# Another order of the first outputs, their copies and the gate counts in a fused attention and two-MoE kernel

### What is the reference?

```python
x = c @ slot_out                      # 3072 x 384, from 32 slots
skip_score = x @ w_skip
do_compute = skip_score > 0
out = x.copy()
xc = x[do_compute]
logits = xc @ w_gate
e_idx = np.argmax(logits, axis=1)
...
for e in range(E):
    mask = e_idx == e
    ...
    h = np.maximum(xc[mask] @ w1[e], 0.0)
    y[mask] = gate_w[mask, None] * (h @ w2[e])
out[do_compute] = xc + y
```

### Which lines change?

The places of the first outputs, of their copies and of the small steps between them are changed on all engines. VectorE copies tiles 8, 12, 16, 19 and 20 (8, 13, 19 and 22 before), and does `route(1)` ahead of its first copy. In `find_mixed` the mask `mixed` is made before the signs; `offsets` signals twice. `count` moves from the second products to right behind `columns_of_g`, into bank 7, with `take_count`, `count_items` and GpSimd's steps. The load of w2 waits for the second part of w1 instead of the first. ScalarE makes the high part of hidden group g+3 behind its scaled tile and not ahead of it. The stores keep their sizes: eleven of two tiles and two of one.

```diff
--- before.py
+++ after.py
@@ -54,10 +54,8 @@
     U_COUNT = 12
     RL_REP, KEEP = 12, 8
     U_EARLY, RL_EARLY, RL_EVERY = 5, 10, 3
-    U_G, U_ROWS, U_PICK = (7, 9, 11), 13, 18
-    COUNTED = 3
     RT = TILES // 2
-    STORES = TILES // 2 + 1
+    STORES = (2,) * (TILES // 2 - 1) + (1, 1)
     assert C == P and B == GE == REP == P // SLOTS and HALVES == 2 and FT == 2 * REP and LANES * SIDES == SLOTS
 
     spot = [(nc.sbuf_base + 31) // 32 * 32]
@@ -350,7 +348,7 @@
 
         def by_scalar(u):
 
-            return u not in (8, 13, 19, 22)
+            return u not in (8, 12, 16, 19, 20)
 
         n_scalar = sum(by_scalar(u) for u in range(TILES))
 
@@ -390,8 +388,8 @@
         guess_ps = bank[4][0:1, 2 * P:2 * P + E]
         SMALL = 440
         sums_ps, off_ps = bank[4][:, SMALL:SMALL + FT], bank[4][:, SMALL + FT:SMALL + 2 * FT]
-        total_ps = bank[4][0:1, SMALL + 2 * FT:SMALL + 2 * FT + REP]
-        count_ps = bank[5][0:1, 0:TILES * E]
+        total_ps = bank[7][0:1, NF - REP:NF]
+        count_ps = bank[7][0:1, NF - REP - TILES * E:NF - REP]
         norms_ps = bank[5][:, NF - FT:NF]
         gt_ps = bank[6][:, 0:FJ].rearrange("p (o s) -> p o s", s=SLOTS)
         m_part_ps, m_ps = bank[5][:, 0:DM], bank[5][:, 0:DM]
@@ -580,7 +578,7 @@
                 w2b_e = w2b.rearrange("e (j h p) d -> e h p j d", h=2, p=P)[bass.ds(e, 1)].squeeze(0)
                 for k in range(KD):
                     sp.dma_start(w1e[:, k], w1b_e[k]).then_inc(w1e_in[k], 16)
-                sp.wait_ge(w1e_in[0], fixed(ne * 16 + 16))
+                sp.wait_ge(w1e_in[1], fixed(ne * 16 + 16))
                 for h in range(2):
                     sp.dma_start(wx[:, h * REP:(h + 1) * REP], w2b_e[h]).then_inc(wx_in[h], 16)
 
@@ -599,15 +597,14 @@
             sp.wait_ge(first_known, 1)
             sp.wait_ge(so_done, 1)
             load_expert(load_first_expert(sp), 0)
-            for u in range(0, TILES, 2):
-                for w in (u, u + 1):
+            u = 0
+            for size in STORES:
+                for w in range(u, u + size):
                     sp.wait_ge(*((y_pool, evacuated[w][1]) if by_pool(w) else evacuated[w]))
-                    if u == TILES - 2:
-                        store(w, 1)
-                if u < TILES - 2:
-                    store(u, 2)
+                store(u, size)
+                u += size
             ni = routed_work(sp, expert, item)
-            sp.wait_ge(stored, fixed(ni * (16 * TILES) - 16 * (TILES - STORES)))
+            sp.wait_ge(stored, fixed(ni * (16 * TILES) - 16 * (TILES - len(STORES))))
             sp.sem_inc(finished, 1)
 
         @block.gpsimd
@@ -731,6 +728,11 @@
             pool.tensor_tensor(lin[:], gts[:, :, 0:SLOTS], bcast(positive[:], 2, SLOTS), ALU.mult).then_inc(lin_ready, 1)
             pool.wait_ge(gate_sum, 5)
             pool.tensor_tensor(gate[:], routed[:], bcast(rs1[:], 2, E), ALU.mult).then_inc(gate_ready, 1)
+            pool.wait_ge(near_ready, 1)
+            settle(pool.tensor_scalar(exp_any[:], near[:], 0.5, None, ALU.is_gt))
+            settle(pool.tensor_tensor(exp_any[:], exp_any[:], closed[:], ALU.mult))
+            settle(pool.tensor_tensor(exp_index[:], exp_any[:], index[:], ALU.mult))
+            pool.tensor_scalar(exp_flag[:, 0:E], exp_any[:], 0.5, None, ALU.is_gt).then_inc(indexed, 1)
             pool.wait_ge(x2_dve, TILES - n_scalar)
             pool.wait_ge(x2_act, n_scalar)
             for u in range(TILES):
@@ -738,12 +740,6 @@
                     n = evacuated[u][1]
                     pool.wait_ge(y_act, n)
                     pool.tensor_tensor(x2[:, u, :], x2[:, u, :], yg[(n - 1) % 4][:], ALU.add).then_inc(y_pool, 1)
-                if u == COUNTED * GT + GT - 1:
-                    pool.wait_ge(near_ready, 1)
-                    settle(pool.tensor_scalar(exp_any[:], near[:], 0.5, None, ALU.is_gt))
-                    settle(pool.tensor_tensor(exp_any[:], exp_any[:], closed[:], ALU.mult))
-                    settle(pool.tensor_tensor(exp_index[:], exp_any[:], index[:], ALU.mult))
-                    pool.tensor_scalar(exp_flag[:, 0:E], exp_any[:], 0.5, None, ALU.is_gt).then_inc(indexed, 1)
 
         @block.vector
         def _(dve):
@@ -986,9 +982,8 @@
 
             by_vector = [u for u in range(TILES) if not by_scalar(u)]
             route(0)
+            route(1)
             take_x2(by_vector[0])
-            route(1)
-            take_x2(by_vector[1])
 
             def take_count():
 
@@ -1007,13 +1002,16 @@
                 dve.tensor_scalar(positive[:], sums_ps, 0.0, None, ALU.is_gt).then_inc(positive_ready, 1)
                 found_next(dve.tensor_copy(g_sum[:], sums_ps), at + 1)
                 found_next(dve.tensor_tensor(g_mean2[:], g_sum[:], g_sum[:], ALU.mult), at + 2)
+                dve.wait_ge(stats_done, 2 * ne + 2)
+                dve.scalar_tensor_tensor(out=mixed[:], in0=norms_ps, scalar=1e-30, in1=g_mean2[:], op0=ALU.add, op1=ALU.is_ge).then_inc(row_ready, 1)
                 dve.wait_ge(positive_ready, ne + 1)
                 dve.tensor_scalar(gts[:, :, SLOTS:GW], positive[:].unsqueeze(2), -2.0, 1.0, ALU.mult, ALU.add).then_inc(sign_ready, 1)
-                dve.wait_ge(stats_done, 2 * ne + 2)
-                dve.scalar_tensor_tensor(out=mixed[:], in0=norms_ps, scalar=1e-30, in1=g_mean2[:], op0=ALU.add, op1=ALU.is_ge).then_inc(row_ready, 1)
+
+            def rank_mixed(ne):
+
                 dve.wait_ge(row_ready, ne + 1)
-                dve.wait_ge(off_done, ne + 1)
-                found_next(dve.scalar_tensor_tensor(out=rank1[:], in0=mixed[:], scalar=0.5, in1=off_ps, op0=ALU.mult, op1=ALU.add), at + 3)
+                dve.wait_ge(off_done, 2 * ne + 1)
+                found_next(dve.scalar_tensor_tensor(out=rank1[:], in0=mixed[:], scalar=0.5, in1=off_ps, op0=ALU.mult, op1=ALU.add), ne * FOUND + 3)
 
             def pick_next(n):
 
@@ -1027,6 +1025,7 @@
 
             def most_mixed(ne):
 
+                dve.wait_ge(off_done, 2 * ne + 2)
                 found_next(dve.tensor_reduce(most[:], total_ps, AX, ALU.max), ne * FOUND + 4)
 
             def count_items(ne, extra):
@@ -1070,18 +1069,23 @@
             dve.wait_ge(room_set, 7)
             dve.wait_ge(sel_set, 4 + REP)
             find_mixed(0)
+            rank_mixed(0)
             pick_next(0)
-            most_mixed(0)
             dve.wait_ge(gate_sum, 4)
             dve.reciprocal(rs1[:], rs1[:]).then_inc(gate_sum, 1)
-            take_g_part(0)
+            take_x2(by_vector[1])
+            most_mixed(0)
+            take_count()
+            count_items(0, 0.0)
             pick_over(0)
             take_x2(by_vector[2])
+            take_g_part(0)
+            take_x2(by_vector[3])
             low_of_g(0)
-            take_x2(by_vector[3])
+            take_x2(by_vector[4])
+            low_of_m(0)
+            low_of_h(0, 0)
             low_of_w(0)
-            low_of_h(0, 0)
-            low_of_m(0)
             low_of_h(1, 0)
             dve.wait_ge(gate_of_ready, 1)
             dve.wait_ge(x2_act, n_scalar)
@@ -1091,9 +1095,6 @@
                         add_y(u, 0, y_dve)
                     if u == g * GT + 1 and g + 2 < GROUPS:
                         low_of_h(g + 2, 0)
-                if g == COUNTED:
-                    take_count()
-                    count_items(0, 0.0)
             dve.wait_ge(indexed, 1)
             link(dve.tensor_reduce(last_index[:], exp_index[:], AX, ALU.max))
             dve.tensor_copy(past_expert[:], last_index[:]).then_inc(table_ready, 1)
@@ -1103,6 +1104,7 @@
 
             def expert(e, ne, ni):
                 find_mixed(ne)
+                rank_mixed(ne)
                 dve.wait_ge(columns_ready, ne + 1)
                 dve.tensor_tensor(lin[:], gts[:, :, 0:SLOTS], bcast(positive[:], 2, SLOTS), ALU.mult).then_inc(lin_ready, 1)
                 low_of_m(ne)
@@ -1116,7 +1118,7 @@
                 low_of_g(ni)
                 low_of_w(ni)
                 dve.wait_ge(gate_of_ready, 1)
-                dve.wait_ge(stored, ni * (16 * TILES) - 16 * (TILES - STORES))
+                dve.wait_ge(stored, ni * (16 * TILES) - 16 * (TILES - len(STORES)))
                 for g in range(GROUPS):
                     low_of_h(g, ni)
                     for u in range(g * GT, (g + 1) * GT):
@@ -1302,22 +1304,21 @@
                     act.wait_ge(y_pool, n - 4)
                 act.activation(yg[(n - 1) % 4][:], bank[u % GT][:, 0:DM], ACT.Copy, scale=gate_of[:, u:u + 1]).then_inc(y_act, 1)
 
-            copies_of_x2(0, U_G[1])
+            copies_of_x2(0, 8)
             act.wait_ge(route_shift, 2)
             act.activation(ra[:], ra[:], ACT.Exp).then_inc(route_exp, 1)
-            copies_of_x2(U_G[1], U_G[2])
+            rows_of_g(0)
+            copies_of_x2(8, 15)
+            linear_part(0)
             act.wait_ge(first_known, 1)
             e_first = load_first_expert(act)
-            rows_of_g(0)
-            copies_of_x2(U_G[2], U_PICK)
```

(39 more changed lines are left out.)

### What did one profiled run look like?

The page is one execution under the profiler, slowest core; times in us unless marked ns, Lnnn a source line. Parts: engine busy times, 40 slices in busy tenths (PEclk is TensorE's granted clock), DMA queues, the critical chain, the costliest instruction groups (busy, mean ns, idle before and its releaser), DMA issues.

```text
span 214.5 us, 6654 instructions
## 1 busy us (share of the span) xinstructions
PE 196.2 (91%) x2593; PEld 145.4 (68%) x2594; DVE 152.0 (71%) x375; ACT 62.7 (29%) x145; POOL 81.0 (38%) x132
## 2 busy tenths in 40 slices
PE   6998999999999999999999999998999997849980
PEld 6987777888888878788877764434355844338770
DVE  3859999879779887988797643785371654248791
ACT  0311223133222222322322461142031472463410
POOL 2259936644645454664230300376020022001350
PEclk9999999999999999999999999999999999799997
DMA  5999989989787989789959999999300492002886
GB/s 139 271 247 238 285 226 318 234 268 262 246 257 202 312 207 276 202 269 281 311 170 395 409 359 428 429 431 420 151 3 0 176 333 80 0 2 73 288 315 214
DMA packets 22737, 52.17 MB, mean 243 GB/s; under 512 B 4656, under 2 KB 14384, under 8 KB 21680
## 3 DMA queue, kind: packets, MB, share of 16 engines
q1 hardware_dynamic: 19248, 46.47, 65.3%
q10 hardware_dynamic: 3456, 5.25, 9.0%
HBM read 46.99 MB, written 4.72 MB: 241 GB/s over the span
## 4 chain that ended last, share of the span: by engine, by line
PE 73%; DVE 11%; issue 4%; SPq 3%; DMA 3%; ACT 2%; DVEq 0%; ACTq 0%
PE ps L1443 11%; PE ps L1385 9%; PE ps L1466 6%; PE ps L1405 6%; PE ps L1594 5%; PE ps L1613 5%; PE ps L1474 4%; PE ps L1455 4%; PE ps L1419 3%; DMA raw<-rT 3%; DVE x L1067 3%; PE ps L1484 2%; PE ps L1675 2%; SPq L479 2%; PE ps L1531 2%
## 5 line engine op out<-in xcount | busy, mean ns | idle before, releaser
L646 POOL TENSOR_TENSOR kt<-raw,dec_k 128x512 f32<-128x512 f32 x23 | 36.3, 1576 | 37.7 <-PE ps L1385 25.6
L832 DVE TENSOR_TENSOR at<-ps,mask 128x1024 f32<-128x1024 f32 x24 | 29.2, 1216 | 1.4 <-PE ps L1385 1.4
L1149 ACT ACTIVATE xt<-ps 128x384 f32<-128x384 f32 x24 | 11.7, 491 | 61.2 <-PE ps L1474 43.3
L1385 PE MATMUL ps<-rt,kt 48*128 48x128 f32 x384 | 27.9, 285 | 1.0 <-DVE at L832 1.0
L638 POOL TENSOR_TENSOR ks<-kn,dec_n 128x384 f32<-128x384 f32 x20 | 22.0, 1100 | 13.5 <-PE ps L1455 11.9
L1385 PEld LDWEIGHTS ps<-rt,kt 48*128 48x128 f32 x384 | 23.3, 187 | 5.0 <-issue 3.6
L1443 PE MATMUL ps<-at,vn 128*64 128x128 f32 x384 | 26.3, 279 | 0.0
L1443 PEld LDWEIGHTS ps<-at,vn 128*64 128x64 f32 x384 | 20.5, 136 | 4.7 <-issue 4.5
L813 DVE TENSOR_TENSOR rt<-raw,dec_r 128x512 f32<-128x512 f32 x24 | 17.9, 745 | 2.7 <-DMA raw<-rT 2.4
L1142 ACT ACTIVATE yt<-ps 128x512 f32<-128x512 f32 x24 | 14.3, 598 | 15.6 <-PE ps L1443 15.6
L835 DVE TENSOR_TENSOR rk<-raw 128x512 f32<-128x512 f32 x24 | 17.8, 742 | 0.3 <-PE ps L1419 0.3
(11 more groups left out here) (255 smaller groups left out, 334.7 us busy)
## 6 DMA issues: line engine op xcount, KB each, us to landing
w_first<-w1a SPq DMA_DIRECT2D x8, 768.0 KB, 6.6
w_first<-w2a SPq DMA_DIRECT2D x8, 768.0 KB, 6.6
a_slot<-w1a SPq DMA_DIRECT2D x4, 1536.0 KB, 15.0
x_slot<-w2a SPq DMA_DIRECT2D x3, 1536.0 KB, 14.0
out<-x SPq DMA_DIRECT2D x11, 384.0 KB, 3.2
kn<-k_nat SPq DMA_DIRECT2D x20, 192.0 KB, 5.4
vn<-v_nat SPq DMA_DIRECT2D x20, 192.0 KB, 5.7
raw<-kT ACTq DMA_DIRECT2D x20, 96.0 KB, 3.4
```

Source lines behind the costliest of these rows:

```text
L646: pool.tensor_tensor(kt[b % 2][:], k_raw[b], dec_k[:], ALU.mult).then_inc(kt_ready, 1)
L832: dve.tensor_tensor(at[i][:], scores.rearrange("p (h c) -> p h c", c=C), bcast(mask[:], 1, H), ALU.mult).then_inc(at_ready, 1)
L1385: last = pe.matmul(scores[:, (h * PAIRS + q) * C:(h * PAIRS + q + 1) * C], kt[i][rows, q, :], rt[i][rows, q, :], start=True, stop=True, sk ...
```

### How long did it take before?

| | us |
|---|---|
| time, median of 3 runs (lowest to highest) | 216.31 (215.92 to 216.56) |
| the profiled execution, its own time | 216.27 |
| its span in the profile | 214.5 |

### What was expected?

The prediction took the order of each engine's queue as the limit, then VectorE's adds after the second products. 2.7 + 2.4 + 0.5 = 5.6 us, less 0.3, gave 216.3 - 5.3 = 211.0 us, range 209.5 to 213.0.

### What happened to the run time?

New time over old: 0.9641, so faster.

The changed kernel took 209.5 us (median of 4, 208.09 to 211.45) against 216.44 for the kernel before in the same measurement; the ratio is 0.9641, interval 0.9551 to 0.9732. It is faster by more than was forecast, and outside the range of 209.5 to 213.0 by the ratio: 216.3 x 0.9641 = 208.5 us. The ratio and its interval leave out executions over 1.5% above the fastest of the same kernel, here one of the four. The profiled execution, the fastest of the four, took 208.09 us; its span is 206.2 us (214.5 before).

What follows compares the result with a forecast made beforehand.

Steps and rivals of the forecast that it cites:

- Offsets 2.7 us sooner: Up to TensorE's offsets: mask made before VectorE's copy, w1's third part up to 1 us earlier; offsets near 176.9, 2.7 us less.
- Third hidden product another 2.4 us sooner: TensorE's 3.03 us wait for m4 before its last hidden product goes, as m4 is made earlier; net 2.4 us less.
- w2 later costs 0.5 us at the linear part: Linear part on TensorE: the later load of w2 may hold it up for about 0.5 us.
- Second products 0.5 us shorter: Second products: the count and its steps leave VectorE's chain, 1.0 us less, 0.5 kept since the stores may limit.
- 0.3 us for new small waits: Whole kernel: 0.3 us taken off the summed gain of 5.6 us for new small waits.
- The way to the other side: Later w2 and outputs 12 to 14 waiting for copies idle TensorE at low clock; about 217.2 us; slower given 0.03.

### Why was the prediction right in direction and too small in size?

The main cause is the order of ScalarE's instructions ahead of the second products, as predicted: the high parts of the slot products, the hidden values and w2 no longer stand behind copies of outputs that TensorE makes last. (A high part is ScalarE's rounded copy of a PSUM bank; VectorE needs it before TensorE has its operand.) With ScalarE's order alone put back, the stage from the offsets to the third hidden product took 12.59 us and not 9.46 at full granted clock, 3.13 us of the 8.30 that the profiled execution became shorter, and TensorE's idle time before the third hidden product came back (2.78 us; 3.03 before the change). An estimated 0.94 of the 3.13 us were the order among the high parts, which was put back with it: the one that TensorE waits for started 0.94 us after the first of the three. No run parts the two. Another 1.96 us came from the second products, where the prediction counted 0.5; that is the step that failed, below.

**Offsets 2.7 us sooner, by taking a copy away from in front of the mask and by w1's third part coming up to 1 us earlier.** The total held, 2.68 us sooner in the span, in part by luck: 0.44 us of it lay ahead of the changed code, where the same program varied by 2 us between two profiles. Of the other 2.24 us, 1.70 are the order of the steps (from w1's third product to the offsets 4.55 us before, 2.85 after); this is read from the two profiles, and no run undid it. 0.54 us are the product with w1's third part, but not because w2 waited longer: with w2's wait put back it came only 0.08 us later. In the profile before the DMA engines moved 291 GB/s from 172.5 to 174.5 us and not 379 as with that wait put back; and TensorE was still making two outputs until 6.41 us after the first routing product, where the changed order has only one between the products and starts this one at 6.12. Which of the two made the difference stays open.

**Third hidden product another 2.4 us sooner.** The profiles show 3.69 us. The mechanism was right; the clock was named but left out of the sum. The kernel before had a granted clock of 0.87 in this stage and the changed one 1.00. The changed code up to here took 9.46 us at 1.00 and 12.13 at 0.72; an estimate between these two gives 10.7 us at 0.87, so about 2.45 us would belong to the order and 1.24 to the clock. The order put back at full clock gives 3.13 us, which leaves 0.56. So the order's part lies between 2.45 and 3.13 us and the clock's between 0.56 and 1.24. The clock's part can't be credited to the change as a sure gain: two further profiles of code that is the same up to here (the changed kernel again, and the one with the high part ahead of the scaled tile) had 0.85 and 0.72 there.

**w2 later costs 0.5 us at the linear part.** This held closely: the six profiles with the later w2 show 0.27 to 0.94 us of waiting, and the one without it took 0.54 us less from the first routing product to the third hidden one. The prediction took it for the price of an earlier w1; only 0.08 us were bought with it. Without it the kernel took 207.98 us on another chip, ratio 0.9564 against 0.9641; the intervals overlap, so the case rests on one pair of profiles and not on the times.

**Second products 0.5 us shorter: the count's 1.0 us, halved because the stores might be the limit.** This is the step that failed. From the third hidden product to the last add the stage took 16.71 us before and 14.75 after, 1.96 less. The count's steps were priced at 1.0 us and then halved; put back alone, they cost 1.27 us, and the stores hid none of it (the tail behind the last add took 5.08 us, and 5.04 in the changed kernel). And the other change of this stage was not priced at all: the high part of a later hidden group was moved behind the scaled tile. Put back alone it cost 1.08 us, since ScalarE's high parts then wait 4.0 us in all for TensorE (0.4 in the changed kernel) with a scaled tile behind them. Both put back gave 16.61 us, nearly the stage before; together they cost 1.86 us, less than the two summed. The prediction took this stage as paced by VectorE's adds, so that only VectorE's steps had a price. The kernel before shows that it was not: between the first and the last add VectorE stood idle for 1.78 us (0.09 after), ScalarE's high parts waited 5.7 us for TensorE, and TensorE's weight loads 1.1 us for banks that ScalarE had not yet read.

**0.3 us for new small waits.** None of that size was left over. The four terms (2.7, 2.4, 0.5 and the 0.3 taken off) miss by 0.0, 1.3, 1.5 and 0.3 us, and 5.3 plus these is 8.4, near the 8.30 of the profiles. By the ratio the gain is 7.8 us; the profile after is that of the fastest execution.

**The way to the other side.** The prediction's own rival had TensorE idle as long as before in other places, at the low clock. TensorE did wait for w2 in the linear part, and the clock did fall in some executions. But the gain of the order is larger: even with 12.13 us in that stage at clock 0.72 it was 1.02 us shorter than before.

The Trainium skill, "TensorE: Matmul & The Clock Gate", Part 1, says that the clock follows how busy TensorE recently was, between two levels, and that the point of change varies from run to run. The two levels and the variation show here: eight equal products took 0.85 us or 1.51 us, at the same place of the same program. That the fall follows how busy TensorE was doesn't show. In the kernel before, which doesn't wait for w2, the granted clock was 1.00 up to 181 us and 0.66 in the microsecond behind it, with TensorE shown busy for 1.36 of the 1.37 us ahead. So a wait for w2 is not needed for it. In three runs of the new order (with the count put back, with the high part put back, with both) it had also fallen before the wait for w2. In a wait of 0.94 us it fell; at waits of 0.38 and 0.57 us it stayed high, and without the wait it stayed high in the one profile there is. What brings the clock down was not settled.

### What carries over to other kernels?

An engine that runs its instructions in order should meet its waits in the order in which they come true: list for each engine what it waits for and when that is ready, and move anything that becomes ready last (here copies of the last outputs, and a high part that needs a whole group) behind what others wait for. Price every line of a diff, also the one-line moves; one such move was worth 1.08 us here. Before holding one load back for another, look at the gap between them: here w2's wait for w1's second part left the DMA engines at 141 GB/s for 2 us (379 without it) and bought 0.08 us.

### What did the runs show of the hardware?

The granted clock in the stage from the offsets to the third hidden product was 1.00, 0.85 or 0.72 in three profiles of the same code up to there, and the stage was 9.46, 11.10 or 12.13 us long. This is 1.6 to 2.7 us more, of which at most 0.6 were a longer wait for w2, and as much as most parts of this change are worth; so stages at equal clock tell more than medians of four times. The stretch ahead of the changed code also varied, by 2.5 us (168.0 to 170.5 us up to the first routing product, over eight profiles, on more than one chip).
